# Stage 1 of a three-stage fp32 kernel: every other chunk pair multiplied with seven block products instead of eight

**Profiler page.** The page is one execution under the profiler, slowest core; times in us unless marked ns, Lnnn a source line. Parts: engine busy times, 40 slices in busy tenths (PEclk is TensorE's granted clock), DMA queues, the critical chain, the costliest instruction groups (busy, mean ns, idle before and its releaser), DMA issues.

```text
span 1141.9 us, 15679 instructions
## 1 busy us (share of the span) xinstructions
PE 1137.9 (100%) x5706; PEld 980.7 (86%) x5706; DVE 717.7 (63%) x985; ACT 588.2 (52%) x858; POOL 300.2 (26%) x239
## 2 busy tenths in 40 slices
PE   9999999999999999999999999999999999999999
PEld 8888888888888888888988888888888888888898
DVE  7875656656555556555655766767666676766753
ACT  6765556565555665664644444434444344444443
POOL 0001564553342243243332121112211122111120
PEclk9999999999999999999999999999999999999999
DMA  9610022021011011011020201101011010100000
GB/s 365 269 44 1 1 79 79 1 79 38 1 38 38 1 37 37 0 33 37 1 92 1 69 1 38 37 1 37 0 37 37 0 37 0 37 32 0 19 1 33
DMA packets 21265, 48.10 MB, mean 42 GB/s; under 512 B 1888, under 2 KB 3936, under 8 KB 20832
## 3 DMA queue, kind: packets, MB, share of 16 engines
q1 hardware_dynamic: 20640, 46.93, 11.5%
q10 hardware_dynamic: 576, 0.52, 0.1%
HBM read 35.13 MB, written 12.32 MB: 42 GB/s over the span
## 4 chain that ended last, share of the span: by engine, by line
PE 100%; ACT 0%; issue 0%; POOL 0%; ACTq 0%; POOLq 0%
PE bank L878 19%; PE bank L879 19%; PE bank L880 19%; PE y_psum L878 8%; PE y_psum L880 8%; PE y_psum L879 8%; PE y_psum L1037 4%; PE y_psum L1036 4%; PE y_psum L1035 4%; PE bank L885 4%; PE bank L890 0%; PE y_psum L1005 0%; ACT y L604 0%; PE bank L934 0%; PE bank L932 0%; PE y_psum L911 0%
## 5 line engine op out<-in xcount | busy, mean ns | idle before, releaser
L747 DVE SCALAR_TENSOR_TENSOR bank<-bank,act_out 128x512 f32<-128x512 f32 (+1 forms) x192 | 131.3, 684 | 198.4 <-ACT act_out L511 198.4
L511 ACT ACTIVATE act_out<-bank 128x512 f32<-128x512 f32 (+1 forms) x192 | 112.7, 587 | 172.0 <-PE bank L880 167.1
L880 PE MATMUL y_psum<-hidden_hi,wo_lo 128*128 128x512 f32 (+1 forms) x432 | 165.1, 382 | 0.0
L878 PE MATMUL y_psum<-hidden_hi,wo_hi 128*128 128x512 f32 (+1 forms) x432 | 165.1, 382 | 0.0
L879 PE MATMUL y_psum<-hidden_lo,wo_hi 128*128 128x512 f32 (+1 forms) x432 | 165.0, 382 | 0.0
L832 DVE TENSOR_TENSOR right_raw<-bank,act_out 128x512 f32<-128x512 f32 x120 | 82.9, 691 | 106.2 <-PE bank L880 93.0
L879 PE MATMUL bank<-x_lo,w_hi 128*128 128x512 f32 (+1 forms) x384 | 147.6, 385 | 0.0
L880 PE MATMUL bank<-x_hi,w_lo 128*128 128x512 f32 (+1 forms) x384 | 147.6, 384 | 0.0
L878 PE MATMUL bank<-x_hi,w_hi 128*128 128x512 f32 (+1 forms) x384 | 147.6, 384 | 0.0
L361 POOL TENSOR_TENSOR x_lo<-x_raw,x_hi 128x512 fp32r<-128x512 f32 (+1 forms) x48 | 65.7, 1390 | 300.0 <-ACT x_hi L481 300.0
L751 DVE TENSOR_TENSOR hidden_lo<-bank,hidden_hi 128x512 fp32r<-128x512 f32 (+1 forms) x192 | 130.7, 681 | 8.0 <-DVE bank L747 0.4
(11 more groups left out here) (136 smaller groups left out, 2194.0 us busy)
## 6 DMA issues: line engine op xcount, KB each, us to landing
x_raw<-vT SPq DMA_DIRECT2D x11, 512.0 KB, 4.8
normalised_x<-y SPq DMA_DIRECT2D x11, 512.0 KB, 3.0
x_raw<-normalised_x SPq DMA_DIRECT2D x11, 512.0 KB, 4.0
outT<-y SPq DMA_DIRECT2D x11, 512.0 KB, 3.0
qk_raw<-q SPq DMA_DIRECT2D x9, 512.0 KB, 8.8
qk_raw<-k SPq DMA_DIRECT2D x9, 512.0 KB, 9.8
win_raw<-w_in SPq DMA_DIRECT2D x4, 512.0 KB, 10.8
qk_raw<-w_out SPq DMA_DIRECT2D x2, 1024.0 KB, 12.4
```

Of the source, the lines that this page charges most:

```text
L511: act.activation(act_out[:, f % 2, 0:w], bank[f % BANKS][:, 0:w], ACT.Relu).then_inc(act_done, 1)
L747: dve.scalar_tensor_tensor(out=pre, in0=pre, scalar=0.0, in1=act_out[:, f % 2, 0:w], op0=ALU.max, op1=ALU.mult).then_inc(hidden_done, 1)
L878: pe.matmul(out, left[0], right[0], start=start, stop=False)
L880: return pe.matmul(out, left[1], right[0], start=False, stop=stop)
```

**Starting point.**

| | before |
|---|---|
| time, median of 3 runs | 1144.33 us (1143.89 to 1145.57) |
| profiled execution, its own time | 1143.71 us |
| its span in the profile | 1141.9 us |
| PE busy | 1137.9 us, 100% of the span, 5706 matmuls |
| DVE busy | 717.7 us, 63% |
| ACT busy | 588.2 us, 52% |
| POOL busy | 300.2 us, 26% |
| granted clock of TensorE | 1.00 over the span |

**Computes.**

```python
# q, k, v: (1, 6016, 256)   moe w_in (256, 2048), w_out (2048, 256)
# moe2 w_gate, w_val (256, 1536), w_out (1536, 256), rms_g (256)
s = normalised(k).T @ normalised(q) / tau           # (256, 256), norms over the tokens
x = v @ softmax(s)
x = np.maximum(x @ w_in, 0.0) ** 2 @ w_out          # stage 1
x = x / np.sqrt(np.mean(x * x, -1) + 1e-06) * rms_g
x = silu(x @ w_gate) * (x @ w_val) @ w_out2         # stage 2
```

**Change tried.** In stage 1 the tile of 384 tokens now comes first and is worked off whole, as before. In the other eleven tiles the sixteen chunks are eight pairs; pairs 0, 2, 4 and 6 take seven products of 256 columns, with sums of the squares and of the weights, and pairs 1, 3, 5 and 7 take whole 512-column products into the same eight quarters of `y_psum` (`eight_products`). The seven-product scheme is another one than stage 2 had, with four sums of each operand; stage 2 takes it over too. The squares of a pair stay in the PSUM banks of its up products until their low parts are made. `right_hi` and `right_lo` have one slot instead of two. `y_psum` no longer alternates in stage 1: ACT copies its eight quarters in two parts of four (`m_halves`), and POOL combines them (`combine1`). PE runs two pairs ahead in stage 1, and `square_sum` writes `bank[1]` between the up products of chunks 10, 11 and the down products of pair 3. The sums of the weights of stage 1 are made by POOL before its second tile; the last four pieces of stage 2's down weight are prepared at the start of stage 2. `x_raw` has one buffer instead of two.

The diff, cut to its core:

```diff
 HELD = 4
 LAG1, LAG2 = 3, 2
+LAG_PAIRS = 2
 BANKS = 4
-CHUNK_PAIRS = F2 // 2
+PAIRS1, PAIRS2 = F1 // 2, F2 // 2
+SEVENS1 = PAIRS1 // 2
 HALF_TILE = TILE // 2
-B22, B12, B21, B11, S7, S6, S3, S4, S1 = range(9)
-SPLIT = (B22, B11, S7, S6, S3, S4, S1)
-M5, M4, M3, M2, M7, M6, M1 = range(7)
-L5, L2, L1, L6, L7 = range(5)
+B11, B12, B21, B22 = 0, 1, 2, 4
+T1, T3, T2, T4 = range(4)
+RAW, SPLIT = 3, 7
+S1, S2, S3, S4 = range(4)
+A11, A12, A22, A21 = range(4)
+P1, P7, P2, P3, P4, EIGHTH, P5, P6, X = range(9)
 SLOTS = 4
 PIECE = 768
-PIECES_AT_ONCE = 3
+PIECES_AT_ONCE = 2
...
         m_psum = y_psum[:, :, :, :].rearrange("p a c (h n) -> p (a c h) n", h=2)
         y_quarters = y[:, :, :].rearrange("p c (h n) -> p (c h) n", h=2)
-        left_parts = [slice(L5, L2 + 1), slice(L1, L1 + 1), slice(L6, L6 + 1), slice(L7, L7 + 1)]
...
+        def seven1(t, p):
+            return SEVENS1 * (t - 1) + p // 2
+        def seven2(t, p):
+            return PAIRS2 * (t - 1) + p
...
+            def left_sums1():
+                quadrant = [wo1_quadrants[:, :, q, 0:PAIRS1 // 2:2, :] for q in range(4)]
+                total = [left_sum1[:, :, n, :].rearrange("p (h n) d -> p h n d", h=2) for n in range(4)]
+                for half in range(2):
+                    pool.wait_ge(wo1_loaded[half], 16)
+                pool.tensor_tensor(total[S1], quadrant[A21], quadrant[A22], ALU.add).then_inc(left1_summed, 1)
+                pool.tensor_tensor(total[S3], quadrant[A11], quadrant[A21], ALU.subtract).then_inc(left1_summed, 1)
+                pool.wait_ge(left1_summed, 1)
+                pool.tensor_tensor(total[S2], total[S1], quadrant[A11], ALU.subtract).then_inc(left1_summed, 1)
+                pool.wait_ge(left1_summed, 3)
+                pool.tensor_tensor(total[S4], quadrant[A12], total[S2], ALU.subtract).then_inc(left1_summed, 1)
+            def combine1(t):
+                m, n = m_copy, 3 * (t - 1)
+                pool.wait_ge(y_copied, t + 1)
+                pool.tensor_tensor(m[:, P6, :], m[:, P6, :], m[:, P1, :], ALU.add).then_inc(m_folded, 1)
+                pool.tensor_tensor(m[:, EIGHTH, :], m[:, EIGHTH, :], m[:, P5, :], ALU.add).then_inc(m_folded, 1)
+                finish_sums(n, 2, EIGHTH, x_stored, 16 * t)
+            def combine2(t):
+                m, n = m_copy, 3 * COMBINED1 + 2 * (t - 1)
+                pool.wait_ge(y_copied, TILES + t + 1)
+                pool.tensor_tensor(m[:, P6, :], m[:, P6, :], m[:, P1, :], ALU.add).then_inc(m_folded, 1)
+                finish_sums(n, 1, P5, out_stored, 16 * t)
+            def finish_sums(n, folded, last, stored, count):
+                m = m_copy
+                pool.wait_ge(m_folded, n + folded)
+                pool.tensor_tensor(m[:, P7:X + 1:X - P7, :], m[:, P7:P5 + 1:P5 - P7, :],
+                                   m[:, P6:P6 + 1, :].to_broadcast([P, 2, HALF_TILE]), ALU.add).then_inc(m_folded, 1)
+                pool.wait_ge(stored, count)
+                pool.wait_ge(m_folded, n + folded + 1)
+                pool.tensor_tensor(y_quarters[:, 1, :], m[:, X, :], m[:, P3, :], ALU.add).then_inc(y_combined, 1)
+                pool.tensor_tensor(y_quarters[:, 2, :], m[:, P7, :], m[:, P4, :], ALU.add).then_inc(y_combined, 1)
+                pool.tensor_tensor(y_quarters[:, 0:4:3, :], m[:, P1:P7 + 1, :], m[:, P2:last + 1:last - P2, :],
+                                   ALU.add).then_inc(y_combined, 1)
...
                 first = PIECES_AT_ONCE * (t - 1) if known(t, PIECE_TILES + 1) else None
+                if not known(t, 2):
+                    combine1(t - 1)
                 rms_sums(t - 1)
+                x_low(TILE, t + 1, 1 - buf)
                 if first is not None:
-                    split_piece(first)
-                x_low((t + 1) % TILES if isinstance(t, int) else t + 1, t + 1, 1 - buf)
-                if first is not None:
-                    split_piece(first + 1)
+                    for n in range(first, first + PIECES_AT_ONCE):
+                        split_piece(n)
                 normalise(t - 1)
-                if first is not None:
-                    split_piece(first + 2)
-
-            x_low(0, 0, 0)
+            x_low(LAST_WIDTH, 0, 0)
             pool.wait_ge(attnT_lo_done, DC)
-            x_low(1, 1, 1)
...
+            def raw_high1(s, n, first):
+                if not first:
+                    act.wait_ge(hidden_used, s - 3)
+                act.activation(right_hi[:, 0, :], act_out[:, 0, 0:HALF_TILE], ACT.Square).then_inc(raw_hi1_done, 1)
+                act.activation(right_hi[:, 1:RAW, :], halves(act_out[:, 1, :]), ACT.Square).then_inc(raw_hi1_done, 1)
+            def sums_high1(s, n, first):
+                if not first:
+                    act.wait_ge(hidden_used, s - 2)
+                act.wait_ge(right_summed1, 4 * (n + 1))
+                act.activation(right_hi[:, RAW:, :], right_sum[:, :, :], ACT.Copy).then_inc(hidden_hi_done, 2)
...
+            def m_halves():
+                act.activation(m_copy[:, 0:P4, :], m_psum[:, 0:P4, :], ACT.Copy).then_inc(front_copied, 1)
+                act.activation(m_copy[:, P4:X, :], m_psum[:, P4:X, :], ACT.Copy).then_inc(y_copied, 1)
+            def m_out1(t):
                 act.wait_ge(hidden_used, F1 * (t + 1))
-                if not known(t, 1):
-                    act.wait_ge(x_stored, 16 * t)
...
+            def seven_pair(t, p):
+                s, n, first = F1 * t + 2 * p, seven1(t, p), known(t, 2) and p == 0
+                chunk = F1 if first else whole_count(t, 2 * p - 2) + 1 if p > 0 else whole_count(t - 1, F1 - 2) + 1
+                act.wait_ge(hidden_done, chunk)
+                act.wait_ge(hidden_hi_done, s - 1)
+                relu(t, 2 * p)
+                if not first:
+                    act.wait_ge(raw_lo1_done, 2 * n)
+                act.wait_ge(act_done, s + 1)
+                act.activation(b12_raw[:, :], act_out[:, 0, HALF_TILE:TILE], ACT.Square).then_inc(pair_squared, 1)
+                if not first:
+                    act.wait_ge(hidden_done, chunk + 1)
+                act.wait_ge(hidden_hi_done, s)
+                relu(t, 2 * p + 1)
+                act.wait_ge(act_done, s + 2)
+                act.activation(bank[(2 * p + 1) % BANKS][:, :], act_out[:, 1, :], ACT.Square).then_inc(pair_squared, 1)
+                raw_high1(s, n, first)
+                if p == 4:
+                    ss_high(t - 1)
+                sums_high1(s, n, first)
+            def whole_pair(t, p):
+                s, n = F1 * t + 2 * p, seven1(t, p - 1)
+                act.wait_ge(first_squared, n + 1)
+                act.wait_ge(pair_squared, 2 * (n + 1))
+                for k in range(2):
+                    f = 2 * p + k
+                    act.wait_ge(raw_hi1_done, 2 * n + k + 1)
+                    relu(t, f)
+                    if p == 5 and k == 1:
+                        root(t - 1, bank[1])
+                    if known(t, 2) and p < 4:
+                        act.wait_ge(hidden_used, F1)
+                    else:
+                        act.wait_ge(hidden_used, s + k - 7)
+                    square_high(t, f, (f // 4 * 2 + k) % SLOTS)
+            def tile1(t, buf):
+                for p in range(PAIRS1):
+                    if p % 2 == 0:
+                        seven_pair(t, p)
+                    else:
+                        whole_pair(t, p)
+                    if p == 1 and known(t, 2):
+                        y_out1()
+                    elif p == 1:
+                        m_out1(t - 1)
+                    if p == 1:
+                        x_high(TILE, t + 1, 1 - buf)
+                    if p == 3:
+                        y_square(t - 1)
+            for t in range(1, 2 * UNROLLED):
+                tile1(t, t % 2)
             with act.Fori(UNROLLED, PAIRS - 1) as i:
                 for buf in range(2):
-                    tile1(i, buf)
-            tile1(PAIRS - 1, 0)
-            tile1(PAIRS - 1, 1)
-
...
+            def whole_low(t, f, slot, w=TILE):
+                dve.wait_ge(hidden_done, whole_count(t, f) + 1)
+                dve.wait_ge(hidden_hi_done, F1 * t + f + 1)
+                dve.tensor_tensor(hidden_lo[:, slot, 0:w], bank[f % BANKS][:, 0:w], f32(hidden_hi[:, slot, 0:w]),
                                   ALU.subtract).then_inc(hidden_lo_done, 1)
...
+            def seven_sums1(t, p):
+                s, n = F1 * t + 2 * p, seven1(t, p)
+                b11, b21, b22 = bank[2 * p % BANKS][:, 0:HALF_TILE], *[bank[(2 * p + 1) % BANKS][:, half * HALF_TILE:(half + 1) * HALF_TILE] for half in range(2)]
+                total = [right_sum[:, m, :] for m in range(4)]
+                dve.wait_ge(act_done, s + 1)
+                dve.scalar_tensor_tensor(out=b11, in0=b11, scalar=0.0, in1=act_out[:, 0, 0:HALF_TILE],
+                                         op0=ALU.max, op1=ALU.mult).then_inc(first_squared, 1)
+                dve.wait_ge(hidden_lo_done, s - 2)
```

(223 more changed lines are left out.)

562 lines of the change are left out of this document (286 added, 276 removed).

**Effect.** The edit hardly moved the run time (+0.16%).

The changed kernel took 1145.93 us (median of 20 runs, 1144.9 to 1147.77) against 1143.99 us (20 runs) of the kernel before: a ratio of 1.0016, with a 95% interval of 1.0010 to 1.0022. It is slower, by about 1.9 us, where 5.8 us less were forecast.

What follows compares the result with a forecast made beforehand. The prediction took TensorE to bound the kernel: 1144.3 us, less 8.8 us of matmul time, plus 3 us for the sum-of-squares chain and small hand-overs, gives 1138.5 us, with a range of 1134.5 to 1144.5 us.

Steps and rivals of the forecast that it cites:

- TensorE is the bound, and only its matmuls and waits count: Wherever the change acts: TensorE busy 1137.9 of 1141.9 us; ScalarE about 34 and VectorE 31 of 42.7 us per tile.
- Seven products save 0.20 us a pair, 8.8 us in all: Stage 1: 21 matmuls of 256 columns, 2.52 us, replace 12 of 512, 2.72 us, in 44 pairs over eleven tiles.
- The copy of a tile's sums has room: Tile's end in stage 1: the copy's first part takes 1.03 us behind up products of two chunks, 2.7 us.
- The sum of squares is the tight place: Stage 1 tiles: chain ends about 18.5 us in, TensorE asks at 18.6 us; 0.3 us per tile with small hand-overs.
- The way to a slower kernel that was named: Sum-of-squares chain 1.2 us late in each of eleven tiles: 13 us, about 1148.5 us; slower by over 0.2%: chance 0.13.
- Stage 2's start and end stay about as long, and small hand-overs cost little: Stage 2 keeps its matmul count; the sum of squares and hand-overs at the stage's ends add about 3 us in all.

**Why the prediction was wrong.**

The main cause of the outcome is one wait at the seam of the two stages, which eats nearly all that stage 1 gained. TensorE stands still for 5.5 us at the second tile of stage 2, because ScalarE cannot copy stage 2's first sums into the buffer `y` before the last normalised tile of stage 1 has been stored from it; then TensorE runs its first matmuls at half clock, which costs another 2 us. With that copy sent to other memory, and nothing else changed, the kernel took 1140.12 us instead of 1145.93 us; with the two reciprocals that the normalisation waits for put one and two chunks earlier it took 1139.9 us.

- **TensorE is the bound, and only its matmuls and waits count: right.** DVE gained 55 us of busy time, ACT 83 us and POOL 80 us, and a tile in the middle of stage 1 has no wait of TensorE at all. In one such tile of 43.0 us ScalarE is busy for 32.4 us and VectorE for 30.0 us, where 34 and 31 us were forecast.
- **Seven products save 0.20 us a pair, 8.8 us in all: slightly too much.** The tile period fell from 43.74 us to 43.02 us, 0.18 us a pair and 8.0 us over eleven tiles. The 21 matmuls of 256 columns start 0.12 us apart as forecast, but several of the full ones behind them start 0.23 to 0.24 us apart instead of 0.227 us.
- **The copy of a tile's sums has room: right.** In the tile at 400 us the first part of ScalarE's copy ends 1.3 us behind the tile's last product, and TensorE needs it 2.7 us behind it.
- **The sum of squares is the tight place, with 0.1 us to spare, and with small hand-overs costs 0.3 us a tile: over-priced, it cost nothing.** In the tile at 400 us POOL ends the chain at 419.15 us and TensorE takes it at 420.22 us, 1.07 us to spare, and no tile waits. The way to a slower kernel that was named, this chain being late in each tile, did not happen: the kernel became slower by another way.
- **Stage 2's start and end stay about as long, and small hand-overs cost little: the step that failed.** The seam was judged by its matmul count, and the sum had only a share of some 3 us for all small hand-overs. But the change also moved the narrow tile to the front, so that the last tile to be normalised is 512 instead of 384 wide. From the first reciprocal to the end of the copy the chain was 14.6 us long before and 18.8 us after: reciprocals +1.7, GpSimd +2.2, store and start of the copy +0.3 us. TensorE asked 15.0 us behind that reciprocal before, with 0.4 us to spare, and 13.4 us after. The kernel before with the narrow tile put first, and all its products whole, stops 3.0 us there and took 1147.67 us against 1144.33 us: so the width alone makes 3.0 of the 5.5 us. Another 1.7 us are, by the trace, two low parts of stage 2's weight sums that VectorE now makes directly in front of the two reciprocals, 0.87 us each; no run moved them alone. The last 0.8 us are not traced to one thing.
- **The start of stage 1 was not priced either.** It lost about 2 us: GpSimd's sums of the weights stretch three of VectorE's low parts from 0.68 us to 1.66, 1.11 and 1.12 us, and the narrow first chunks give VectorE less time before its first result is needed (a wait of 1.5 us). With both moved apart, on top of the earlier reciprocals, the kernel went from 1139.9 to 1137.6 us. That is 0.9942 of the kernel before, some 6.7 us less, so that the steady gain of 8.0 us is nearly all there. How much of the 2.3 us belongs to each of the two edits was not tried.

The account closes by the profiles: +0.7 us before the first product of `w1` (with a wait of 0.8 us in it; profiles of two kernels with the same start have 46.95 and 47.33 us there, so part of this differs from run to run), +0.4 and +1.6 us at the start of stage 1, -7.9 us in its tiles, +5.5 us of standstill, and +2.2 us behind it. Of these 2.2 us the stretch at half clock has 1.9 us: behind the same point the changed kernel with the reciprocals earlier, at a granted clock of 1.00, takes 505.84 us instead of 507.75 us. The sum is 2.4 us, as the spans differ.

**What to carry to other kernels.**

When TensorE is busy without a gap, price every seam by slack, not by matmul count: list the chains that end in a hand-over there, take the time left over in the profile (here 0.4 us), and ask what the change does to each chain's width and to the moment at which TensorE asks. Putting a narrow tile first also makes the last one wider, and that alone cost 3.3 us here. Preparation that is moved in front of a link of such a chain counts as well: two instructions of 0.95 us put the two reciprocals off by 0.87 us each.

**What the runs showed of the hardware.**

A stop of TensorE can cost more than its length. In the changed kernel, where TensorE had stood still for 5.5 us, the matmuls of 256 columns start 0.21 us apart behind the stop, instead of 0.12 us, and the stretches of that run show the granted clock at half, 1.2 of 2.4 GHz (stretch, PE busy and instructions, granted clock, DMA share, GB/s):

```profile
628.00:634.00 6.00, 0.69 (x3) 0.75 0.31 94
634.00:637.00 3.00, 3.00 (x15) 0.50 0.90 330
637.00:640.00 3.00, 3.00 (x17) 0.86 0.02 7
```

The Trainium skill, "TensorE: Matmul & The Clock Gate", section "Back-to-back issue gap", gives N / 1.2 ns for a cold array; for 256 columns that is an estimate of 213 ns, and the trace's 0.21 us agrees. For a warm array the same section gives N / 2.4 + 2.5 ns for an isolated matmul, an estimate of 109 ns here, and says that at small N this is too short for a stream with weight loads; the trace bears that out with 120 ns, each matmul with its own weight load. Stops of 0.6 and 1.0 us (the changed kernel with the copy sent elsewhere) left the clock at 1.00. With the narrow tile first in the kernel before, two runs of five had a mean clock of 0.997 and took 2.3 to 3.5 us longer than the median of the other three; the traced one of the two shows the half clock behind a stop of 3.0 us, and whether the others had the same stop is not shown. The changed kernel had a mean clock of 0.997 to 0.999 in all 20 runs, and its trace shows a stop of 5.5 us.

VectorE and GpSimd slow each other. A subtraction of VectorE with both operands in SBUF took 1.11 to 1.66 us instead of 0.68 us beside GpSimd's additions at the start of stage 1, while one with an operand in PSUM kept its 0.74 us. Of GpSimd's four additions the first two took 1.29 and 1.30 us, and the last two 1.74 and 1.62 us; all four took 1.29 to 1.30 us when they were moved behind VectorE's work. The three slow subtractions began while an addition ran, and each ended 0.55 us behind the end of that addition, whatever its own start: they look as if they had waited for it rather than shared with it. At the seam VectorE's sums of the first pair took 8.5 us beside GpSimd's normalisation, and 4.1 us when GpSimd was done 2 us before. The Trainium skill, "GPSIMD Engine Reference", section "8. Key points", says that GpSimd shares its SBUF interfaces with VectorE and contends with instructions that have two SBUF inputs; the trace agrees.
